# Two token blocks per matmul in the gated stage of a fused attention and feed-forward kernel

## The chip, the core and the metric

The kernel runs on one core of a Trainium2 chip. The metric is the device time of one execution, in microseconds (us), and a version's time is the median of its runs. The core has a matmul engine (TensorE, PE in the profile, with its weight loads under PEld), a vector engine (VectorE, DVE), a scalar engine (ScalarE, ACT), a general engine (GpSimd, POOL), and a sync engine (SyncE, SP) that here issues DMA transfers. Every engine works through its own list in order; semaphores tie the lists together.

## The reference

Attention on 2 x 768 tokens with 8 heads of 64, then a SoLU feed-forward network, then a gated one. The change lies in the last of them alone:

```python
def _moe2_ref(x, w_gate, w_val, w_out, rms_g):
    rms = np.sqrt(np.mean(x * x, axis=-1, keepdims=True) + 1e-06)
    xn = x / rms * rms_g
    g = xn @ w_gate
    silu = g * (1.0 / (1.0 + np.exp(-g)))
    val = xn @ w_val
    return (silu * val @ w_out).astype(np.float32)
```

There are 1536 tokens, 512 model columns and 1536 hidden columns.

## The kernel before

The first stage runs attention and the SoLU network tile by tile (12 tiles of 128 tokens) and is not touched. The second stage is the gated network. Its hidden columns go in 6 weight groups `j` of 256, its tokens in 3 blocks `b` of 512; one `one_step(j, b)` is one group times one block, s = 3j + b, so there are 18 steps, of which 9 (groups 2 to 4) run in a hardware loop. Every factor is kept as a rounded part `_hi` and a remainder `_lo`, and `product` (L467) makes three matmuls of each product, L468 to L470.

Within a step the gate and value products are formed together by a seven-product scheme (`P1` to `P7`). `widen(j, b, i)` (L1674) makes one of the seven: for each of two slices of 128 hidden columns and each of two contraction slices it calls `product`, so it issues 12 matmuls of 256 token columns, into the two halves of one PSUM bank. VectorE and ScalarE combine the products (`copy_1`, `gate_1`, `sum_u2`, `sum_w`, `sum_u3`, `val_2`, `val_1`, `gate_2`), apply SiLU and multiply (`gate_value`), and split the result into `act_hi` and `act_lo` (`round_act`, `split_act`). `narrow(j, b, i)` (L1706) multiplies that by the output weights: 6 matmuls of 512 columns for each of the 4 token tiles of a block, alternating between two PSUM banks, and `add_out` (L1369) adds each result to `out_acc`.

The order is written out by hand. In TensorE's list a step is P1, P2, P6, P5, P7, then output tiles 0 and 1 of the step before, then P4, P3, then output tiles 2 and 3 of the step before (L1767). The third step of a group also rounds and splits the weights of the next group (`round_w`, `split_w`); the output weights of a group are split in its second step (`round_down`, `split_down`, L1434). SyncE loads the next weights as soon as the last ones are split (`load_w`, `load_down`, L508 to L524). After the last step four output tiles remain (L1848), and each finished tile is stored (`store_out`, L526).

P4 uses the PSUM bank of P2, P3 that of P6, and P7 that of P1 (`product_ps`, L237), so `widen` waits for the readers of those banks: for P7 that `copy_1` of the same step has read P1, for P1 that `val_2` of the step before has read P7.

## Time and profile before

| what | value |
|---|---|
| median of 3 runs | 562.22 us (561.65 to 562.44) |
| the profiled execution | 561.54 us |
| its span, first to last instruction | 559.4 us |
| mean granted TensorE clock | 0.993 of full speed |
| TensorE matmul busy | 523.5 us, 94% of the span |
| VectorE busy | 440.4 us, 79% |
| ScalarE busy | 294.6 us, 53% |

The span is what the rows show; 2.1 us of the profiled execution lie around it. Lines of the timeline give start, duration, engine, source line, operation, what is written and read, and the size. Matmuls overlap in their pipeline, so the cost of one in a stream is the distance from its start to the next start, not its duration. The second stage's PSUM banks carry names that the first stage gave them: `scores_a` is P1 and P7, `scores_b` P2 and P4, `turned` P6 and P3, `mixed` P5, and `hidden` the output tiles.

### The profile page before, as it was taken

The numbers are of one execution on the slowest core, as the hardware profiler recorded it, in microseconds if no ns is written. First come the engines' busy times: TensorE is split into PE (matmuls) and PEld (weight loads), VectorE is DVE, ScalarE is ACT, GpSimd is POOL, SyncE is SP. The second block draws the span as 40 slices with busy tenths as digits, with TensorE's granted clock in tenths as the row PEclk, the third lists the DMA queues.
The fourth block names the chain that finished last, engine by engine and source line by source line (L and its number), as shares of the span: only waits on it lengthen the run. The fifth ranks groups of instructions, "written<-read, shape, count | busy, mean of one in ns | idle before, by whom it ended". The sixth has DMA issues, their size and how long they took to land.

```text
span 559.4 us, 10244 instructions
## 1 busy us (share of the span) xinstructions
PE 523.5 (94%) x3481; PEld 460.7 (82%) x3481; DVE 440.4 (79%) x955; ACT 294.6 (53%) x649; POOL 107.7 (19%) x192
## 2 busy tenths in 40 slices
PE   1775999999999999999999999999999999999997
PEld 1654778888778788877899999999999999999996
DVE  5778989888979987877879857877877787786666
ACT  3667666778787788767756531412432332141221
POOL 4530221041211131324423130030002004000000
PEclk9999899999999999999999999999999999999999
DMA  8666443465444354101030011021021002100013
GB/s 214 184 189 190 113 110 105 132 196 136 139 133 123 89 159 119 39 1 38 1 114 1 12 66 38 1 77 39 1 75 37 0 3 72 37 0 2 26 51 149
DMA packets 23715, 44.93 MB, mean 80 GB/s; under 512 B 2812, under 2 KB 8968, under 8 KB 23672
## 3 DMA queue, kind: packets, MB, share of 16 engines
q1 hardware_dynamic: 23360, 44.38, 26.7%
q8 instruction: 23, 0.38, 0.3%
q14 instruction: 20, 0.16, 0.1%
q10 hardware_dynamic: 312, 0.01, 0.0%
HBM read 39.13 MB, written 5.24 MB: 79 GB/s over the span
## 4 chain that ended last, share of the span: by engine, by line
PE 67%; DVE 18%; ACT 6%; issue 4%; POOL 2%; DMA 1%; ACTq 0%; DVEq 0%; SPq 0%
PE hidden L468 8%; PE hidden L469 8%; PE hidden L470 8%; PE scores_b L470 3%; PE scores_a L470 3%; PE scores_a L469 3%; PE scores_b L469 3%; PE scores_a L468 3%; PE scores_b L468 3%; PE turned L468 3%; PE turned L469 3%; PE turned L470 3%; PE turned L1576 2%; PE y_acc L468 2%; PE y_acc L470 2%
## 5 line engine op out<-in xcount | busy, mean ns | idle before, releaser
L860 ACT ACTIVATE acts<-gate 128x512 fp32r<-128x512 f32 x36 | 22.8, 632 | 117.7 <-DVE gate L1361 110.6
L469 PE MATMUL hidden<-down_lo,acts 128*128 128x512 f32 x144 | 56.6, 393 | 0.0
L470 PE MATMUL hidden<-down_hi,acts 128*128 128x512 f32 x144 | 56.5, 392 | 0.0
L468 PE MATMUL hidden<-down_hi,acts 128*128 128x512 f32 x144 | 56.3, 391 | 0.0
L1378 DVE TENSOR_TENSOR out_acc<-hidden,out_acc 128x512 f32<-128x512 f32 x60 | 41.4, 690 | 12.2 <-PE hidden L470 10.5
L748 ACT ACTIVATE probs_t<-turned 116x512 f32<-116x512 f32 x48 | 28.6, 596 | 40.9 <-PE turned L1576 40.8
L738 ACT ACTIVATE probs<-logits,neg_max 128x232 f32<-128x232 f32 x96 | 45.8, 483 | 5.6 <-DVE neg_max L1175 5.6
L468 PE MATMUL hidden<-in_hi,xt_hi 128*128 128x512 f32 x96 | 42.6, 444 | 5.6 <-DVE xt_lo L1198 3.0
L468 PE MATMUL scores_a<-yt_hi,w_hi 128*128 128x256 f32 x144 | 40.9, 284 | 0.0
L468 PE MATMUL turned<-yt_hi,w_hi 128*128 128x256 f32 x144 | 40.8, 284 | 0.0
L468 PE MATMUL scores_b<-yt_hi,w_hi 128*128 128x256 f32 x144 | 40.8, 283 | 0.0
L469 PE MATMUL scores_b<-yt_lo,w_hi 128*128 128x256 f32 x144 | 40.7, 283 | 0.0
L469 PE MATMUL scores_a<-yt_lo,w_hi 128*128 128x256 f32 x144 | 40.7, 283 | 0.0
L470 PE MATMUL scores_b<-yt_hi,w_lo 128*128 128x256 f32 x144 | 40.7, 283 | 0.0
L470 PE MATMUL scores_a<-yt_hi,w_lo 128*128 128x256 f32 x144 | 40.7, 283 | 0.0
L469 PE MATMUL turned<-yt_lo,w_hi 128*128 128x256 f32 x144 | 40.7, 283 | 0.0
L470 PE MATMUL turned<-yt_hi,w_lo 128*128 128x256 f32 x144 | 40.5, 281 | 0.0
L728 ACT ACTIVATE qk_hi<-qk_raw 128x720 fp32r<-128x720 f32 x48 | 38.3, 799 | 3.5 <-DMA qk_raw<-qk_pairs 2.7
L468 PE MATMUL y_acc<-out_hi,ln_hi 128*128 128x512 f32 x96 | 39.8, 414 | 0.0
L470 PE MATMUL hidden<-in_hi,xt_lo 128*128 128x512 f32 x96 | 38.9, 405 | 0.0
L469 PE MATMUL hidden<-in_lo,xt_hi 128*128 128x512 f32 x96 | 38.9, 405 | 0.0
L1576 PE MATMUL turned<-ident,probs 128*116 128x128 f32 x192 | 31.4, 289 | 7.1 <-ACT probs L738 7.1
(184 smaller groups left out, 1585.6 us busy)
## 6 DMA issues: line engine op xcount, KB each, us to landing
qk_raw<-qk_pairs SPq DMA_DIRECT2D x96, 180.0 KB, 3.2
v_in<-v_windows SPq DMA_DIRECT2D x12, 448.0 KB
w_raw<-w_gate SPq DMA_DIRECT2D x6, 512.0 KB, 3.7
w_raw<-w_val SPq DMA_DIRECT2D x6, 512.0 KB, 4.7
down_raw<-w_down SPq DMA_DIRECT2D x6, 512.0 KB, 3.6
out<-out_acc SPq DMA_DIRECT2D x12, 256.0 KB, 2.0
staging<-w_in SPq DMA_DIRECT2D x2, 1024.0 KB, 7.8
staging<-w_out SPq DMA_DIRECT2D x2, 1024.0 KB, 6.4
```

Of the source, the lines that this page charges most:

```text
L468: pe.matmul(acc, hi, other_hi, start=first, stop=False)
L469: pe.matmul(acc, hi, other_lo, start=False, stop=False)
L470: return pe.matmul(acc, lo, other_hi, start=False, stop=last)
L728: nc.scalar.activation(qk_hi[:, p % 2], qk_raw[:, p], ACT.Copy).then_inc(qk_rounded, 1)
L738: nc.scalar.activation(probs[:, p % 2, h], logits[:, 2 * (p % 2) + h], ACT.Exp, bias=neg_max[:, even, head:head + 1], scale=-1.0, accum_ou ...
L748: nc.scalar.activation(probs_t[:, p], turned[0:HALF, :], ACT.Copy).then_inc(probs_t_ready, 1)
L860: nc.scalar.activation(act_hi[:, half].rearrange("p f n -> p (f n)"), gate[:, half], ACT.Copy).then_inc(act_rounded, 1)
L1378: nc.vector.tensor_tensor(out_acc[:, 4 * b + i], o_ps[i % 2], out_acc[:, 4 * b + i], ALU.add).then_inc(out_added, 1)
L1576: ins = pe.transpose(turned[0:HALF, at:at + P], probs[:, p % 2, h, half * HALF:(half + 1) * HALF], ident[:])
```

## The change

From group 1 on, blocks 1 and 2 are multiplied together. Their factors lie in one tensor, `both_hi` and `both_lo`, 14336 bytes apart. A pair step takes one slice of 128 hidden columns and both blocks: each of the seven products becomes 6 matmuls of 512 columns, whose moving operand is two pieces of 256 columns. A group is then two pair steps (one for each slice of hidden columns) and a `SINGLE` step for block 0, done as before. Group 0 stays as it was. P4 and P3 of the later steps get PSUM banks of their own (`y_acc`, `turned_x`).

The output tiles of a pair need both pair steps, so `hosted` places them later: the third step of a group runs those of the pair's first half, the first step of the next group those of its second half, and the second step of the next group those of the single block. The second step of group 1 runs none, and after the last step eight output tiles remain in place of four. `round_down` and `split_down` go from the second step of a group to the third. The remaining edits carry the numbering of tiles and waits along. The diff, cut to its core:

```diff
...
+    SINGLE = 2
...
-            yt_hi[1] = sbuf(two, "yt1_hi", [P, PRODUCTS, 2, HALF_T], F32R)
...
-            yt_lo[1] = sbuf(two, "yt1_lo", [P, PRODUCTS, 2, HALF_T], F32R)
+            both_hi = sbuf(two, "both_hi", [P, 2, PRODUCTS, 2, HALF_T], F32R)
...
+            pair_act_hi = [sbuf(two, f"pair_act_hi_{half}", [P, 2, TOKENS], F32R) for half in range(2)]
+            pair_act_lo = [sbuf(two, "pair_act_lo_0", [P, 2, TOKENS], F32R)]
...
-            yt_hi[2] = sbuf(two, "yt2_hi", [P, PRODUCTS, 2, HALF_T], F32R)
...
-            yt_lo[2] = sbuf(two, "yt2_lo", [P, PRODUCTS, 2, HALF_T], F32R)
...
+            both_lo = sbuf(two, "both_lo", [P, 2, PRODUCTS, 2, HALF_T], F32R)
...
+            pair_act_lo.append(sbuf(two, "pair_act_lo_1", [P, 2, TOKENS], F32R))
+            for b in (1, 2):
+                yt_hi[b], yt_lo[b] = both_hi[:, b - 1], both_lo[:, b - 1]
...
-        product_ps = {P1: scores[0], P2: scores[1], P6: turned, P5: mixed, P7: scores[0], P4: scores[1], P3: turned}
+        first_ps = {P1: scores[0], P2: scores[1], P6: turned, P5: mixed, P7: scores[0], P4: scores[1], P3: turned}
+        later_ps = {**first_ps, P4: y_acc, P3: turned_x}
...
+        def product_ps(s, i):
+            return first_ps[i] if known(s) and s < blocks else later_ps[i]
+
+        def act_of(j, u, half):
+
+            if is_first(j) or u == SINGLE:
+                return [a[:, half].rearrange("p f n -> p (f n)") for a in (act_hi, act_lo)]
+            return [a[half][:, u] for a in (pair_act_hi, pair_act_lo)]
...
+        def tile_of(j, g, i):
+
+            if is_first(j):
+                return 4 * g + i
+            return i if g == SINGLE else 4 * (1 + i // 2) + 2 * g + i % 2
...
+        def hosted(j, u):
+
+            if is_first(j):
+                return (j, u - 1)
+            if known(j) and j == 1 and u < SINGLE:
+                return (0, blocks - 1) if u == 0 else None
+            return {0: (j - 1, 1), 1: (j - 1, SINGLE), SINGLE: (j, 0)}[u]
...
-                sp.dma_start(out_tiles[q], out_acc[:, q]).then_inc(out_stored, 16)
+                tt = tile_of(groups - 1, q // 4, q % 4)
+                sp.dma_start(out_tiles[tt], out_acc[:, tt]).then_inc(out_stored, 16)
...
                 nc.scalar.activation(gate[:, half], gate[:, half], ACT.Silu).then_inc(silu_ready, 1)
 
...
+            def round_act(j, u, half):
+                s = blocks * j + u
                 act.wait_ge(act_ready, 2 * s + half + 1)
-                if not (known(s) and s == 0):
-                    act.wait_ge(down_ready, 4 * s - (2 if half == 0 else 0))
-                nc.scalar.activation(act_hi[:, half].rearrange("p f n -> p (f n)"), gate[:, half], ACT.Copy
-                                     ).then_inc(act_rounded, 1)
+                if is_first(j):
+                    if u > 0:
+                        act.wait_ge(down_ready, 4 * s - (2 if half == 0 else 0))
+                elif u == SINGLE:
+                    act.wait_ge(down_ready, tiles * j)
+                elif not (known(j) and j == 1):
+                    act.wait_ge(down_ready, tiles * (j - 1) + 4 * (half + 1))
+                nc.scalar.activation(act_of(j, u, half)[0], gate[:, half], ACT.Copy).then_inc(act_rounded, 1)
 
...
                 ahead = more and b == blocks - 1
-                if b == 1:
+                if b == SINGLE and not is_first(j):
...
+                if b == 1 and i == P3:
+                    dve.wait_ge(ln_turned, N1 * tiles)
...
-            def split_act(s, half):
-                dve.wait_ge(act_rounded, 2 * s + half + 1)
...
+            def split_act(j, u, half):
+                dve.wait_ge(act_rounded, 2 * (blocks * j + u) + half + 1)
+                hi, lo = act_of(j, u, half)
+                nc.vector.tensor_tensor(lo, gate[:, half], hi.bitcast(F32), ALU.subtract).then_inc(act_split, 1)
...
+            def add_out(group, i):
+                if group is None or is_first(group[0]):
                     return
-                done = tiles * j + 4 * b + i
+                j, g = group
+                done = tiles * j + 4 * g + i
                 dve.wait_ge(down_ready, done + 1)
...
-                if known(j) and j == 1:
-                    dve.wait_ge(out_copied, 4 * b + i + 1)
-                else:
-                    dve.wait_ge(out_added, done - tiles + 1)
-                nc.vector.tensor_tensor(out_acc[:, 4 * b + i], o_ps[i % 2], out_acc[:, 4 * b + i], ALU.add
-                                        ).then_inc(out_added, 1)
+                dve.wait_ge(out_added, done - tiles + 1)
+                tt = tile_of(j, g, i)
+                nc.vector.tensor_tensor(out_acc[:, tt], o_ps[i % 2], out_acc[:, tt], ALU.add).then_inc(out_added, 1)
 
...
-                before = (j, b - 1) if b > 0 else (j - 1, blocks - 1)
-                split_act(s - 1, 1)
+                before = hosted(j, b)
+                split_act(*((j, b - 1) if b > 0 else (j - 1, blocks - 1)), 1)
...
-                if b == 1:
+                if b == SINGLE and not is_first(j):
                     split_down(j)
...
-            one_step(1, 0, True)
+            for b in range(SINGLE):
+                one_step(1, b, True)
             dve.wait_ge(out_copied, tiles)
             dve.sem_inc(out_added, tiles)
-            for b in range(1, blocks):
-                one_step(1, b, True)
+            one_step(1, SINGLE, True)
...
-            split_act(steps - 1, 1)
-            for i in range(4):
-                add_out(groups - 1, blocks - 1, i)
+            split_act(groups - 1, SINGLE, 1)
+            for g in (1, SINGLE):
+                for i in range(4):
+                    add_out((groups - 1, g), i)
...
-                if i == P2 and not first:
-                    pe.wait_ge(corner_added, CORNERS * (s - 1) + VAL_1)
-                if i == P6 and not first:
-                    pe.wait_ge(corner_added, CORNERS * (s - 1) + GATE_2)
...
+                early = known(s) and s <= blocks
...
+                    if i == P2:
+                        pe.wait_ge(corner_added, CORNERS * (s - 1) + (VAL_1 if early else GATE_1))
+                    if i == P6:
+                        pe.wait_ge(corner_added, CORNERS * (s - 1) + (GATE_2 if early else SUM_U2))
...
-                if i == P4:
-                    pe.wait_ge(corner_added, CORNERS * s + GATE_1)
-                if i == P3:
-                    pe.wait_ge(corner_added, CORNERS * s + SUM_U2)
...
+                        pe.wait_ge(corner_added, CORNERS * s + SUM_U2)
+                elif known(s) and s == blocks:
+                    if i == P4:
+                        pe.wait_ge(y_squared, tiles)
+                    if i == P3:
+                        pe.wait_ge(yt_scaled, tiles)
+                else:
+                    if i == P4:
+                        pe.wait_ge(corner_added, CORNERS * (s - 1) + VAL_1)
+                    if i == P3:
+                        pe.wait_ge(corner_added, CORNERS * (s - 1) + GATE_2)
+                if is_first(j) or b == SINGLE:
+                    at = b if is_first(j) else 0
+                    for f in range(2):
+                        cols, here = slice(f * P, (f + 1) * P), slice(f * HALF_T, (f + 1) * HALF_T)
+                        for k in range(2):
+                            ins = product(pe, product_ps(s, i)[:, here], w7_hi[:, i, k, cols], w7_lo[:, i, k, cols],
+                                          yt_hi[at][:, i, k], yt_lo[at][:, i, k], k == 0, k == 1)
+                else:
+                    cols = slice(b * P, (b + 1) * P)
+                    acc = product_ps(s, i)[:].rearrange("p (b n) -> p b n", b=2)
+                    for k in range(2):
+                        ins = product(pe, acc, w7_hi[:, i, k, cols], w7_lo[:, i, k, cols],
+                                      both_hi[:, :, i, k], both_lo[:, :, i, k], k == 0, k == 1)
+                ins.then_inc(product_ready, 1)
...
+            def narrow(group, i):
+                if group is None:
+                    return
+                j, g = group
+                n = 4 * (blocks * j + g) + i
+                if is_first(j) or g == SINGLE:
+                    half, cols = i // 2, slice(i % 2 * P, (i % 2 + 1) * P)
+                    pe.wait_ge(act_split, 2 * (blocks * j + g) + half + 1)
+                    hi, lo = act_hi[:, half], act_lo[:, half]
+                else:
+                    half, cols = g, slice(i * P, (i + 1) * P)
+                    pe.wait_ge(act_split, 2 * (blocks * j + 1) + half + 1)
+                    hi, lo = pair_act_hi[half], pair_act_lo[half]
+                if g == 0:
+                    pe.wait_ge(down_split, 2 * (j + 1))
+                if known(n) and n < 2:
+                    pe.wait_ge(ln_steps, LN_STEPS * (tiles - 1) + 2)
+                elif known(n) and n < tiles + 2:
+                    pe.wait_ge(out_copied, n - 1)
+                else:
+                    pe.wait_ge(out_added, n - 1)
...
+                    ins = product(pe, o_ps[i % 2], hi[:, f, cols], lo[:, f, cols],
                                   down_hi[:, f], down_lo[:, f], f == 0, f == 1)
...
-                before = (j, b - 1) if b > 0 else (j - 1, blocks - 1)
+                before = hosted(j, b)
...
-            for i in range(4):
-                narrow(groups - 1, blocks - 1, i)
+            for g in (1, SINGLE):
+                for i in range(4):
+                    narrow((groups - 1, g), i)
...
```

## Rows read from the trace of the kernel before

**Rows 1.** The page: busy time by engine, then matmul and granted clock in 40 slices
```profile
PE 523.5 (94%) x3481; PEld 460.7 (82%) x3481; DVE 440.4 (79%) x955; ACT 294.6 (53%) x649; POOL 107.7 (19%) x192
...
PE   1775999999999999999999999999999999999997
...
PEclk9999899999999999999999999999999999999999
```

**Rows 2.** Stretches: length; PE, PEld, DVE, ACT, POOL busy (count); clock, DMA share, GB/s
```profile
316.70:332.30 15.60, 15.60 (x109) 14.59 (x108) 8.97 (x13) 5.06 (x9) 5.17 (x4) 1.00 0.22 69
332.30:347.90 15.60, 15.60 (x110) 14.60 (x109) 10.74 (x17) 4.72 (x9) 0.00 (x0) 1.00 0.13 35
347.90:363.49 15.59, 15.59 (x110) 14.57 (x108) 12.77 (x21) 7.30 (x12) 0.00 (x0) 1.00 0.00 1
...
535.02:550.60 15.58, 15.58 (x109) 14.59 (x108) 9.99 (x16) 3.10 (x5) 0.00 (x0) 1.00 0.18 67
```

**Rows 3.** Timeline of TensorE in one step, at the boundaries of its parts
```profile
363.49 0.28 PE L468 MATMUL scores_a<-yt_hi,w_hi 128*128 128x256 f32 x1
...
363.73 0.30 PE L470 MATMUL scores_a<-yt_hi,w_lo 128*128 128x256 f32 x1
363.86 0.28 PE L468 MATMUL scores_a<-yt_hi,w_hi 128*128 128x256 f32 x1
...
364.93 0.28 PE L468 MATMUL scores_b<-yt_hi,w_hi 128*128 128x256 f32 x1
...
370.69 0.39 PE L468 MATMUL hidden<-down_hi,acts 128*128 128x512 f32 x1
...
373.45 0.28 PE L468 MATMUL scores_b<-yt_hi,w_hi 128*128 128x256 f32 x1
...
376.34 0.39 PE L468 MATMUL hidden<-down_hi,acts 128*128 128x512 f32 x1
```

**Rows 4.** Timeline of TensorE: 512-column matmuls of the first stage and at the end
```profile
277.20 0.40 PE L468 MATMUL y_acc<-out_hi,ln_hi 128*128 128x512 f32 x1
...
280.18 0.39 PE L469 MATMUL y_acc<-out_lo,ln_hi 128*128 128x512 f32 x1
...
551.99 0.39 PE L468 MATMUL hidden<-down_hi,acts 128*128 128x512 f32 x1
...
553.35 0.39 PE L468 MATMUL hidden<-down_hi,acts 128*128 128x512 f32 x1
...
555.85 0.39 PE L470 MATMUL hidden<-down_hi,acts 128*128 128x512 f32 x1
```

**Rows 5.** Timeline of VectorE, then ScalarE, across the end of a step
```profile
422.61 1.80 DVE L1361 TENSOR_TENSOR gate<-partial,gate 128x512 f32<-128x512 f32 x1
424.34 0.68 DVE L1355 TENSOR_TENSOR gate<-turned,partial 128x512 f32<-128x512 f32 x1
...
428.40 1.29 DVE L1319 TENSOR_TENSOR down_lo<-down_raw,down_hi 128x512 fp32r<-128x512 f32 x2
...
427.66 1.14 ACT L844 ACTIVATE down_hi<-down_raw 128x512 fp32r<-128x512 f32 x2
428.70 0.57 ACT L850 ACTIVATE partial<-scores_a 128x512 f32<-128x512 f32 x1
```

**Rows 6.** Idle time of VectorE, 300 to 550 us: who ended it, total, times, longest
```profile
DVE partial L1350 <- PE scores_b L470: 13.0, 15, 3.0
DVE gate L1325 <- PE scores_b L470: 9.4, 12, 1.5
```

**Rows 7.** Timeline of GpSimd: the last of a group's weight sums
```profile
422.58 1.29 POOL L710 TENSOR_TENSOR sums<-w_raw,sums 128x512 f32<-128x512 f32 x1
```

**Rows 8.** Timeline of VectorE at the end: last remainder, last addition
```profile
551.56 0.69 DVE L1365 TENSOR_TENSOR acts<-gate,acts 128x512 fp32r<-128x512 f32 x1
...
556.27 0.69 DVE L1378 TENSOR_TENSOR out_acc<-hidden,out_acc 128x512 f32<-128x512 f32 x1 [0.67 <-PE hidden L470]
```

**Rows 9.** DMA issues of 545 to 560 us: count, size of each, us to landing
```profile
out<-out_acc SPq DMA_DIRECT2D x7, 256.0 KB, 2.0
```

More of the change, by code:

```diff
@@ L933, in one_step @@
                     copy_out(after, 1)
-                round_act(s, 0)
+                round_act(j, b, 0)
                 take_silu(s, 1)
@@ L939, in one_step @@
                     copy_out(after, 2)
-                round_act(s, 1)
+                round_act(j, b, 1)
                 if after is not None:
@@ L984, in _ @@
             round_down(0)
-            round_act(0, 0)
+            round_act(0, 0, 0)
             copy_y(last, 1)
@@ L989, in _ @@
             copy_1(1)
-            round_act(0, 1)
+            round_act(0, 0, 1)
             round_y(2, 0)
@@ L1001, in _ @@
             round_y(2, 5)
-            round_act(1, 0)
+            round_act(0, 1, 0)
             round_y(2, 6)
@@ L1006, in _ @@
             copy_out(0, 3)
-            round_act(1, 1)
+            round_act(0, 1, 1)
             one_step(0, 2, True)
@@ L1679, in widen @@
                     pe.wait_ge(w2_split, PRODUCTS * j + i + 1)
-                first = known(s) and s == 0
-                if first and i == P1:
-                    pe.wait_ge(logits_ready, heads * tiles)
-                    pe.wait_ge(probs_t_ready, pairs * tiles)
-                    pe.wait_ge(x_ready, tiles)
-                if i == P1 and not first:
-                    pe.wait_ge(corner_added, CORNERS * (s - 1) + VAL_2)
-                if i == P2 and not first:
-                    pe.wait_ge(corner_added, CORNERS * (s - 1) + VAL_1)
@@ L1693, in widen @@
                 if i == P7:
                     pe.wait_ge(partial_copied, s + 1)
-                if i == P4:
-                    pe.wait_ge(corner_added, CORNERS * s + GATE_1)
-                if i == P3:
-                    pe.wait_ge(corner_added, CORNERS * s + SUM_U2)
-                for f in range(2):
-                    cols, here = slice(f * P, (f + 1) * P), slice(f * HALF_T, (f + 1) * HALF_T)
-                    for k in range(2):
-                        ins = product(pe, product_ps[i][:, here], w7_hi[:, i, k, cols], w7_lo[:, i, k, cols],
-                                      yt_hi[b][:, i, k], yt_lo[b][:, i, k], k == 0, k == 1)
@@ L1704, in widen @@
-                ins.then_inc(product_ready, 1)
-            def narrow(j, b, i):
-                s = blocks * j + b
-                half, cols = i // 2, slice(i % 2 * P, (i % 2 + 1) * P)
-                pe.wait_ge(act_split, 2 * s + half + 1)
-                if b == 0:
-                    pe.wait_ge(down_split, 2 * (j + 1))
-                if known(s) and s == 0 and i < 2:
-                    pe.wait_ge(ln_steps, LN_STEPS * (tiles - 1) + 2)
-                elif known(s) and 4 * s + i < tiles + 2:
-                    pe.wait_ge(out_copied, 4 * s + i - 1)
-                else:
-                    pe.wait_ge(out_added, 4 * s + i - 1)
-                for f in range(2):
-                    ins = product(pe, o_ps[i % 2], act_hi[:, half, f, cols], act_lo[:, half, f, cols],
+                if known(s) and s < blocks:
+                    if i == P4:
+                        pe.wait_ge(corner_added, CORNERS * s + GATE_1)
+                    if i == P3:
[6 more added lines that the diff above has]
+                else:
+                    if i == P4:
+                        pe.wait_ge(corner_added, CORNERS * (s - 1) + VAL_1)
+                    if i == P3:
+                        pe.wait_ge(corner_added, CORNERS * (s - 1) + GATE_2)
```

73 lines of the change are left out of this document (37 added, 36 removed).

## The prediction

> **What bounds the kernel now.** I read the page first. TensorE is busy for 94% of the span, and in the 40 slices its row stands at 9 from the fifth slice to the one before the last, with the clock row at 9 beside it, so almost everywhere the higher of its two levels, 2.4 GHz, is granted [rows 1]. A busy share alone doesn't make a bound, so I cut the second stage into its steps. In the fourth, fifth, sixth and eighteenth step TensorE's busy time equals the length of the stretch, 15.60 of 15.60 us and the like, while VectorE has 9.0 to 12.8 us of work and ScalarE 3.1 to 7.3 [rows 2]. The waits say the same from the other side: VectorE's longest idle times end with a product from TensorE [rows 6]. So here TensorE never stands, and the time of a step is the sum of what its matmuls take. The reader should then ask for start-to-start distances, because the durations (0.28 and 0.39 us) overlap.
>
> **The matmuls.** One product of 12 matmuls with 256 columns runs from 363.49 to 364.93, 1.44 us or 0.120 us each; the five products P1 to P7 run from 363.49 to 370.69, 7.20 us, again 1.44 each [rows 3]. Two output tiles, 12 matmuls of 512 columns, run from 370.69 to 373.45, 2.76 us or 0.230 us each [rows 3]. Twice 0.120 is 0.240: a pair of 256-column matmuls costs 0.010 us more than one with 512 columns. That isn't peculiar to the output tiles: in the first stage 13 distances between 277.20 and 280.18 make 0.229 us, and at the end 17 between 551.99 and 555.85 make 0.227 [rows 4].
>
> The change swaps 12 x 0.120 = 1.44 us for 6 x 0.230 = 1.38 us in each product of a pair step, so 0.06 us each. There are 7 products in a step, 2 pair steps in a group and 5 groups (1 to 5): 70 products, 420 wide matmuls in place of 840, and 70 x 0.06 = 4.2 us. All of it lies on the path, since TensorE has no idle time in which to lose it. The bounds: at the end-of-run distance of 0.227 a product takes 1.36 us and the gain is 5.5 us; below, a wide matmul whose moving operand lies in two pieces is shown by no row, as every moving operand before is one run of columns. The nearest row for a piece on its own is the 256-column matmul, 0.120, which makes 0.240 for two and no gain; the longest distance within a product is 0.13 (363.73 to 363.86) [rows 3], which makes 0.26 and a loss of 0.12 us a product, 8.4 us. I take 0.230, because the 512-column rows agree to 0.003 us over three sets of operands, and because a piece still brings 256 columns in a row.
>
> The weight loads halve with the matmuls. PEld is busy for 14.6 of 15.6 us [rows 2] but beside the matmuls, so what they free is no time.
>
> Here a rule speaks for a smaller gain. The Trainium skill, "TensorE: Matmul & The Clock Gate", section "Wait — 56ns, not 53.3ns?", gives the distance of warm matmuls as columns over 2.4 GHz plus a fixed 2.5 ns or so, however many columns. By it 420 saved matmuls would return 420 x 2.5 ns = 1.05 us, an estimate from that page. The rows above differ from it: 0.120 and 0.230 us stand against 0.109 and 0.216, and the surplus per matmul saved is 10 ns, not 2.5; the rows decide, and the rule stands beside the second rival.
>
> **The waits of the products.** P4 and P3 no longer wait for readers of the same step, and P2 and P6 wait for earlier readers than before. TensorE stands nowhere before, so this returns nothing. P7 still waits for `copy_1` and P1 for `val_2`; the latter I cost below.
>
> **The moved output tiles.** Their count is unchanged, so they cost TensorE the same 1.38 us each. A tile now waits for remainders made a step or more earlier, except at the end. The price sits in the second step of group 1, which has none: 7 x 1.38 = 9.7 us instead of 15.6. VectorE has 17 operations there in the step as it stands, 10.74 us, of which the four additions and the two of `split_down` go, so some 7 us of work fit into 9.7 [rows 2]. The tight place is the next step, which brings `round_down` on ScalarE ahead of `copy_1`. Before, the run from `gate_2` (424.34) over SiLU, multiply, `round_act` and `round_down` to the end of `copy_1` (428.70 + 0.57) took 4.93 us [rows 5]. A reader starts about 0.19 us after the last column (555.85 + 0.23 against 556.27) [rows 4, 8]. So `copy_1` ends 5.1 us after the short step, and P7 wants it at 4 x 1.44 = 5.76 us. A margin of 0.6 us: nothing. If the multiply before `gate_2` takes 1.80 us as in that row and not the usual 0.69 [rows 5], P7 comes 0.5 us late, once. `val_2` needs P7 plus two additions of about 0.7 us, while P4 and P3 give it 2.76 us before P1 of the next step: no stall.
>
> **The moved split of the output weights.** `split_down` (1.29 us) enters the third step, which already holds the splits of the next weights: 12.77 + 1.29 = 14.1 us of VectorE work in 15.6 us [rows 2, 5]. `round_down` (1.14 us) waits there for the last output tile of the previous group, which ends just as the step begins, so it is done before P1 is. Behind it on ScalarE stands `copy_1`, which isn't wanted before P7. VectorE runs late by a few additions at the end of that step, but P1 to P7 of the next wait for weights split several microseconds before and the pair steps lose two operations. On SyncE `load_down` of the next group waits one step longer, and behind it stands `load_w`; that one waits for the first step of the next group in any case, so it isn't delayed. GpSimd's sums of those weights end at 423.87 [rows 7], in the first step of group 3 (the seventh of 15.59 us after 316.70, from 410.2 on) and over one step ahead of their use in the third. All of it costs nothing; if the cover failed, the whole of 1.29 + 1.14 us would fall on each of 4 or 5 groups, 10 to 12 us, but `copy_1` would have to come over 3 us later first (it can begin 1.5 us into the step and need not before 5.2).
>
> **The end.** The last remainder is ready at 552.25 (551.56 + 0.69) and the tiles that use its half begin at 553.35 [rows 4, 8], so no gap is there to close. With eight tiles behind the last product its cover grows by four tiles, 5.5 us, which returns nothing. Ten stores in place of six come 1.36 us apart; they land within 2.0 us of their issue [rows 9], and the six show no queue. The new wait in `split_y` is covered: `split_ln`, ahead of it in VectorE's list, needs the same transposes.
>
> **Sum.** -4.2 us on TensorE, 0 for the rest. On the profiled execution's own 561.54 us this makes 557.3; the median of the runs lies 0.7 us above it, so I forecast 562.2 - 4.2 = 558.0 us.
>
> **The rivals.**
> Slower: each piece of a two-piece operand starts up afresh at the longest distance seen, 0.13 us. Then a wide matmul takes 0.26 us, each product 1.56, and the kernel 562.2 + 8.4 = 570.6 us. The place is every pair product; it decides from a distance of 0.240 us on. For it: no row shows such an operand. Against it: it would have to cost more than two separate matmuls do. The Trainium skill, "SBUF — State Buffer", section "Door 1: The DMA port swizzle (why `[64,N]` ≈ `[32,N]`)", ties the loss of strided reads to leaving a 16-byte line, and a piece here is a kilobyte long; no run here shows it, and it lowers this chance.
> Nothing returns: the surplus belongs to columns or pieces rather than to matmuls, so a wide one takes 0.240 us and the time stays 562.2. Against it stand the three rates of 0.227 to 0.230 [rows 3, 4]. The Trainium skill's rule above ("TensorE: Matmul & The Clock Gate") would make it 561.2, which a measurement could hardly tell from this.
> A stall in the short step: P7 waits 0.5 to 2 us for `copy_1`, and the kernel ends at 558.5 to 560.0.
> More returns: the wide products run at the 0.227 of the quiet end, 556.7.
>
> **How the numbers follow.** Forecast 0.70, more 0.06, a stall 0.06, nothing 0.10, slower 0.08. The range takes in the forecast, most of the case above it and the stall: 556.6 to 560.4. A measurement of this kernel tells 0.2%, about 1.1 us, from no change. Faster by more than that: 0.70 + 0.06 + 0.06 = 0.82; the same 0.10; slower 0.08.
>
> **What the profile of the changed kernel would show.** Pair products as 6 matmuls 0.230 us apart, 1.38 us each, and pair steps of 15.2 us where a step was 15.6; the third steps unchanged; no idle TensorE in the step after the short one; a span of about 555.2 us with the same end behind the last matmul. I'm wrong if the distance in pair products is 0.235 us or more, if TensorE's busy time falls below the length of a step, or if P7 there begins with a wait for `copy_1`.

## The result and the profile after

The changed kernel takes 559.11 us (median; 558.49 to 559.78). Beside it the kernel before ran at 562.22 us (561.61 to 562.96): a ratio of 0.9945, 95% interval 0.993 to 0.996. The forecast was 558.0 us, so the sign is right and the gain is 3.1 us in place of 4.2. The profiled execution took 559.78 us, with a span of 557.8 us.

The page of the kernel after: busy time by engine, then matmuls and granted clock in 40 slices.

```profile
PE 521.1 (93%) x3061; PEld 439.8 (79%) x3061; DVE 438.6 (79%) x955; ACT 294.1 (53%) x649; POOL 108.7 (19%) x192
...
PE   1766899999989999999999999999999999999997
...
PEclk9998799999999999999999999999999999999999
```

Beside [rows 1] there are 420 matmuls and weight loads fewer. Matmul time fell by 2.4 us, weight loads by 20.9; the span fell by 1.6 us (559.4 to 557.8), so the saved weight loads aren't in it. The stretches of the kernel after come next (columns as in [rows 2]): two pair steps with the short step and a third step between them.

```profile
318.34:333.56 15.22, 15.22 (x67) 12.38 (x66) 8.86 (x13) 5.58 (x11) 5.70 (x4) 1.00 0.22 71
333.56:343.27 9.71, 9.71 (x43) 7.88 (x42) 5.07 (x8) 2.31 (x4) 0.00 (x0) 1.00 0.00 0
343.27:358.84 15.57, 15.57 (x110) 14.58 (x108) 14.57 (x25) 9.12 (x16) 0.00 (x0) 1.00 0.10 35
358.84:374.14 15.30, 15.30 (x68) 12.39 (x66) 11.47 (x18) 3.02 (x5) 5.51 (x4) 1.00 0.21 70
```

TensorE is busy for the whole of each stretch, the short one too, and the granted clock is 1.00 throughout (the higher level). So in these stretches all of the gain has to be in what matmuls cost. TensorE's timeline at the boundaries of the parts (columns as in [rows 3]):

```profile
318.34 0.39 PE L494 MATMUL scores_a<-both_hi,w_hi 128*128 128x512 f32 x1
...
325.27 0.40 PE L494 MATMUL hidden<-down_hi,acts 128*128 128x512 f32 x1
...
328.03 0.39 PE L494 MATMUL y_acc<-both_hi,w_hi 128*128 128x512 f32 x1
...
365.77 0.40 PE L494 MATMUL hidden<-down_hi,pair_act_hi 128*128 128x512 f32 x1
...
368.57 0.39 PE L494 MATMUL y_acc<-both_hi,w_hi 128*128 128x512 f32 x1
...
554.25 0.39 PE L496 MATMUL hidden<-down_hi,acts 128*128 128x512 f32 x1
```

Five wide products take 325.27 - 318.34 = 6.93 us, 1.386 each, where [rows 3] had 7.20 for five narrow ones (1.440). Two output tiles take 2.76 us as before, but the two from 365.77 on take 2.80. Behind the last matmul lie 557.8 - 554.25 = 3.55 us, as before.

For what follows I need a finer measure than the median. **The stage** is the time from the first product of group 1 to the start of the last matmul: 554.25 - 318.34 = 235.91 us after, 555.85 - 316.70 = 239.15 us before. Executions differ mostly ahead of it. The stage itself repeats: after, hi_one_piece and shared_banks have the same matmuls and nearly the same operand places, and each has 235.91 us, the last two on different chips, while the time ahead of the stage differs among the three by 1.6 us. The stage is read from one execution of each kernel; it splits into the 105 products of groups 1 to 5 and the output tiles. The kernel before was run again beside each, with medians of 561.87 to 562.22 us, and every ratio below is taken to those runs.

| kernel | median, us | products | tiles | stage |
|---|---|---|---|---|
| before | 562.22 | 151.18 | 87.97 | 239.15 |
| after | 559.11 | 147.54 | 88.37 | 235.91 |
| layout_alone | 558.97 | 149.26 | 87.35 | 236.61 |
| pair_256_wide | 559.37 | 149.35 | 87.99 | 237.34 |
| hi_one_piece | 558.76 | 147.54 | 88.37 | 235.91 |
| lo_places_swapped | 557.60 (one execution) | 147.47 | 88.18 | 235.65 |
| shared_banks | 558.17 (one execution) | 147.54 | 88.37 | 235.91 |
| apart_32_bytes | 559.04 | 148.35 | 88.09 | 236.44 |
| apart_all_blocks | 560.34 | 149.29 | 88.20 | 237.50 |
| after_apart | 558.64 | 147.54 | 87.75 | 235.29 |
| apart_64_bytes | 559.63 | 148.30 | 88.41 | 236.70 |
| moved_64_only | 557.63 | 147.06 | 88.34 | 235.39 |
| weights_apart | 560.95 | 148.64 | 89.42 | 238.06 |
| after_moved_64 | 557.01 | 146.23 | 88.48 | 234.71 |

One of the eleven executions of weights_apart took 2106.2 us, and its median is that of the other ten (561.09 with it).

From before to after the stage fell by 3.24 us: 3.64 less in the products, 0.40 more in the output tiles.

### The profile page after: what moved, and what is told of

Its sections match the earlier page's. It is cut to its first block, busy times and chain, and to the rows that moved or that the text cites. A ratio compares the mean times of both kernels' runs of the same rounds, so it can differ in the third digit from the quotient of the medians.

```text
span 557.8 us, 9398 instructions
## 1 busy us (share of the span) xinstructions
PE 521.1 (93%) x3061; PEld 439.8 (79%) x3061; DVE 438.6 (79%) x955; ACT 294.1 (53%) x649; POOL 108.7 (19%) x192
## 4 chain that ended last, share of the span: by engine, by line
PE 67%; DVE 18%; ACT 7%; issue 4%; POOL 2%; DMA 1%; ACTq 0%; DVEq 0%; SPq 0%
PE hidden L494 8%; PE hidden L495 8%; PE hidden L496 8%; PE y_acc L494 3%; PE y_acc L496 3%; PE y_acc L495 3%; PE scores_a L494 3%; PE scores_a L495 3%; PE scores_a L496 3%; PE turned L1609 2%; DVE k_lo L1188 2%; DVE ln_lo L1282 2%; ACT probs L765 2%; PE mixed L1624 2%; PE scores_b L494 2%
## 5 line engine op out<-in xcount | busy, mean ns | idle before, releaser
L496 PE MATMUL y_acc<-out_hi,ln_lo 128*128 128x512 f32 x96 | 37.7, 393 | 0.0
L495 PE MATMUL y_acc<-out_lo,ln_hi 128*128 128x512 f32 x96 | 37.6, 391 | 0.0
L1609 PEld LDWEIGHTS turned<-ident,probs 128*116 128x116 f32 x192 | 24.8, 144 | 15.8 <-ACT probs L765 9.8
L1188 DVE TENSOR_TENSOR k_lo<-qk_raw,qk_hi 128x464 fp32r<-128x464 f32 x48 | 31.3, 653 | 6.0 <-ACT qk_hi L755 5.8
L882 ACT ACTIVATE gate<-gate 128x512 f32<-128x512 f32 x36 | 22.8, 632 | 18.1 <-DVE gate L1360 16.5
L496 PE MATMUL hidden<-down_hi,pair_act_lo 128*128 128x512 f32 x80 | 31.5, 394 | 0.0
L495 PE MATMUL hidden<-down_lo,pair_act_hi 128*128 128x512 f32 x80 | 31.5, 394 | 0.0
L494 PE MATMUL hidden<-down_hi,pair_act_hi 128*128 128x512 f32 x80 | 31.4, 393 | 0.0
L1208 DVE CUSTOM_DVE_ANT_0 logits<-scores_a,bias 128x232 f32<-128x232 f32 x48 | 18.9, 393 | 12.5 <-PE scores_b L1597 12.2
L494 PEld LDWEIGHTS hidden<-in_hi,xt_hi 128*128 128x128 f32 x96 | 19.0, 198 | 10.8 <-DVE xt_lo L1231 5.3
```

The costliest lines, as they stand in the source:

```text
L494: pe.matmul(acc, hi, other_hi, start=first, stop=False)
L495: pe.matmul(acc, hi, other_lo, start=False, stop=False)
L496: return pe.matmul(acc, lo, other_hi, start=False, stop=last)
L882: nc.scalar.activation(gate[:, half], gate[:, half], ACT.Silu).then_inc(silu_ready, 1)
L1188: nc.vector.tensor_tensor(k_lo[:, p % 2], qk_raw[:, p, 0:KEYS], hi[:, 0:KEYS], ALU.subtract)
L1208: nc.vector.tensor_tensor_reduce(logits[:, 2 * (p % 2) + h], scores[h][:, 0:WIN], b, -S_SCALE, 3.0e38, ALU.add, ALU.min, neg_max[:, even, ...
```

## First question: width or place?

One thing in the trace of after doesn't fit the prediction. Group 0 is multiplied as before, in matmuls of 256 columns, and only the places of blocks 1 and 2 in memory have changed. Yet a product there takes 307.11 - 305.70 = 1.41 us and not 1.44:

```profile
305.70 0.28 PE L494 MATMUL turned<-both_hi,w_hi 128*128 128x256 f32 x1
...
307.11 0.28 PE L494 MATMUL mixed<-both_hi,w_hi 128*128 128x256 f32 x1
```

So there are two theories: W, the gain comes from wide matmuls, as predicted; L, it comes from where the operands lie. The first two kernels do one without the other.

**layout_alone**: the kernel before, with the places of after for blocks 1 and 2 (the first stage's sums move along, and one wait of VectorE is added for them).

```diff
-            yt_hi[1] = sbuf(two, "yt1_hi", [P, PRODUCTS, 2, HALF_T], F32R)
...
+            both_hi = sbuf(two, "both_hi", [P, 2, PRODUCTS, 2, HALF_T], F32R)
...
+            both_lo = sbuf(two, "both_lo", [P, 2, PRODUCTS, 2, HALF_T], F32R)
+            for b in (1, 2):
+                yt_hi[b], yt_lo[b] = both_hi[:, b - 1], both_lo[:, b - 1]
```

> The kernel before, with one thing of the change: the factors of blocks 1 and 2 lie where the change puts them (both rounded parts in one place, both remainders in another); every matmul is as before. Theory W (width): a 256-column matmul costs 0.120 us wherever its operands lie, a product 1.440 us, so the time is that of before, 562.2 us. Rival L (place): in the profile after, the 256-column products of blocks 1 and 2 in group 0 took 1.410 us and not 1.440, so the new place alone lowers a product of these blocks by 0.03 us; 14 products in each of groups 1 to 5 make 2.1 us, those of group 0 another 0.4, and the time is 559.7 to 560.1 us.

Measured: 558.97 us, ratio 0.9948 (0.9934 to 0.9963). TensorE's timeline in a step of block 1, then in one of block 0, whose places are those of before:

```profile
332.28 0.28 PE L466 MATMUL scores_a<-both_hi,w_hi 128*128 128x256 f32 x1
...
339.34 0.40 PE L466 MATMUL hidden<-down_hi,acts 128*128 128x512 f32 x1
...
342.06 0.28 PE L466 MATMUL scores_b<-both_hi,w_hi 128*128 128x256 f32 x1
...
362.94 0.28 PE L466 MATMUL scores_a<-yt_hi,w_hi 128*128 128x256 f32 x1
...
370.15 0.39 PE L466 MATMUL hidden<-down_hi,acts 128*128 128x512 f32 x1
```

Block 1: 7.06 us for five products, 1.412 each. Block 0: 7.21 us by these lines, 1.44 each as in before. The same instructions at the same width differ by 2% with the place of their operands, and the tiles behind the quick ones are quicker too (2.72 us, where those of the same step took 2.75). Without one wide matmul this kernel is as quick as after. L's mechanism holds, and W's 562.2 does not; the time lies 0.7 us below L's range, which had nothing for the tiles (0.62 in the stage).

**pair_256_wide**: after, with each wide matmul as two of 256 columns.

```diff
-                    for k in range(2):
-                        ins = product(pe, acc, w7_hi[:, i, k, cols], w7_lo[:, i, k, cols],
-                                      both_hi[:, :, i, k], both_lo[:, :, i, k], k == 0, k == 1)
+                    for e in range(2):
+                        for k in range(2):
+                            ins = product(pe, acc[:, e], w7_hi[:, i, k, cols], w7_lo[:, i, k, cols],
+                                          both_hi[:, e, i, k], both_lo[:, e, i, k], k == 0, k == 1)
```

> The changed kernel, with each wide matmul of a pair step split into two of 256 columns; order, places, banks and waits as changed. Theory W: a product goes from 1.387 back to 1.440 us, 70 of them 3.7 us, and the time is 559.1 + 3.7 = 562.8 us. Rival L: with the new places a product of 256-column matmuls takes 1.410 us, so the width itself is worth 70 x 0.023 = 1.6 us, and the time is 560.7 us.

Measured: 559.37 us, ratio 0.9959 (0.9944 to 0.9973), below what either theory gave and nearer to L's; the intervals of this kernel, of layout_alone and of after overlap. Five of its products, and then two output tiles:

```profile
331.70 0.28 PE L494 MATMUL scores_a<-both_hi,w_hi 128*128 128x256 f32 x1
...
338.77 0.28 PE L494 MATMUL y_acc<-both_hi,w_hi 128*128 128x256 f32 x1
...
379.74 0.40 PE L494 MATMUL hidden<-down_hi,acts 128*128 128x512 f32 x1
...
382.46 0.28 PE L494 MATMUL y_acc<-both_hi,w_hi 128*128 128x256 f32 x1
```

7.07 us, 1.414 each. So width gives 1.414 - 1.386 = 0.028 us a product here, not 0.06, and part of it goes back: the tiles from 379.74 take 2.72 us, those of the same step in after 2.76. The stage resolves it: places alone -2.54 us (239.15 to 236.61), the rest of the change without width, that is its order, its banks and its places for the pair's activations, +0.73 (to 237.34, nearly all in the tiles), width on top -1.43 (to 235.91: -1.81 in products, +0.38 in tiles). The sum is -3.24; it is a split in this order of steps, and no kernel here has width in the old places. In the medians width is worth 0.3 us, which isn't told from nothing.

## The two disputed costs of the prediction, and the place of a remainder

**hi_one_piece**: after, with the two blocks side by side within each product in `both_hi`, so that two of three moving operands are one run of 512 columns.

```diff
-            both_hi = sbuf(two, "both_hi", [P, 2, PRODUCTS, 2, HALF_T], F32R)
+            both_hi = sbuf(two, "both_hi", [P, PRODUCTS, 2, 2, HALF_T], F32R)
```

> The changed kernel, with the rounded parts of blocks 1 and 2 laid side by side, so that two of the three wide matmuls of a product read one run of 512 columns; the third still reads two pieces. If two pieces cost something, the distance of the one-piece matmuls falls from 0.231 us to the 0.227 of the quiet end, a product from 1.387 to about 1.37, and 70 of them give 1.1 us: 558.0 us. If pieces cost nothing, the distances stay and the time is 559.1 us, within 0.4.

Measured: 558.76 us, ratio 0.9939 (0.9926 to 0.9953), against 0.9945 for after. Five products:

```profile
333.55 0.39 PE L494 MATMUL scores_a<-both_hi,w_hi 128*128 128x512 f32 x1
...
340.49 0.40 PE L494 MATMUL y_acc<-both_hi,w_hi 128*128 128x512 f32 x1
```

6.94 us, 1.388 each, and the stage is 235.91, as in after to the hundredth. A second piece costs nothing. The pieces of `both_hi` also moved here, by whole multiples of 1024 bytes, and no rate changed with it.

**shared_banks**: after, with P4 and P3 back in the banks of P2 and P6 and waiting for their readers.

```diff
-        later_ps = {**first_ps, P4: y_acc, P3: turned_x}
+        later_ps = first_ps
```

> The changed kernel, with P4 and P3 of all steps back in the banks of P2 and P6, and the waits of before for them. The prediction costs the separate banks at nothing: TensorE stands in no step, and the time is 559.1 us within 0.8. If the banks of their own carry the short step of group 1, P2 or P6 of the step behind it waits and a gap of up to 1 us stands there.

Measured: 558.17 us in one execution, 0.9 below 559.1 where 0.8 was allowed; the stage is 235.91 again, so that lies ahead of it. The stretch of the step behind the short one, where such a wait would bite first:

```profile
341.67:357.24 15.57, 15.57 (x110) 14.58 (x109) 14.57 (x25) 9.12 (x16) 0.00 (x0) 1.00 0.11 35
```

TensorE is busy for 15.57 of 15.57 us, as in after, and for all 9.71 us of the short step too. The separate banks return nothing, as predicted.

**lo_places_swapped**: in after, the output tiles of a pair's second half are slower (2.80 us) than those of its first half (2.76). Their remainders, `pair_act_lo_1` and `pair_act_lo_0`, lie in different regions; here they change places.

```diff
-            pair_act_lo = [sbuf(two, "pair_act_lo_0", [P, 2, TOKENS], F32R)]
+            pair_act_lo = [None, sbuf(two, "pair_act_lo_1", [P, 2, TOKENS], F32R)]
...
-            pair_act_lo.append(sbuf(two, "pair_act_lo_1", [P, 2, TOKENS], F32R))
+            pair_act_lo[0] = sbuf(two, "pair_act_lo_0", [P, 2, TOKENS], F32R)
```

> The changed kernel, with the places of the two remainder tensors of the pair's activations exchanged. In the profile after, two output tiles of a pair's second half took 2.794 us and of its first half 2.758. If the place of the remainder is the cause, the first half now takes 2.79 and the second 2.76; if it is the order or what runs beside them, nothing moves. The total stays at 559.1 us either way, within 0.3.

Measured: 557.60 us in one execution, 1.5 below the expected 559.1; the stage, 235.65, is only 0.26 shorter, and the rest lies ahead of it. Two tiles of the first half, then two of the second:

```profile
348.71 0.40 PE L494 MATMUL hidden<-down_hi,pair_act_hi 128*128 128x512 f32 x1
...
351.50 0.28 PE L494 MATMUL y_acc<-yt_hi,w_hi 128*128 128x256 f32 x1
...
364.10 0.40 PE L494 MATMUL hidden<-down_hi,pair_act_hi 128*128 128x512 f32 x1
...
366.86 0.39 PE L494 MATMUL y_acc<-both_hi,w_hi 128*128 128x512 f32 x1
```

Now the first half takes 2.79 us (2.78 in the later groups) and the second 2.76. The slow rate went with the place. Here the operand whose place counts is the stationary one (a remainder of the activations is loaded as weights), so place matters to weights as well.

## Second question: which place?

In before the two parts of every factor lie 14336 bytes apart, a multiple of 64. In after, those of blocks 1 and 2 lie 133728 bytes apart: 32 over a multiple of 64. Theory A takes that remainder for the cause; its rival G, that the parts lie in different regions.

**apart_32_bytes**: before, with 32 unused bytes between the parts of block 1 and of block 2 and 32 behind them (and the first stage's sums beside them moved along).

```diff
+            sbuf(two, "apart_1", [P, 8])
             yt_lo[1] = sbuf(two, "yt1_lo", [P, PRODUCTS, 2, HALF_T], F32R)
+            sbuf(two, "back_1", [P, 8])
...
+            sbuf(two, "apart_2", [P, 8])
             yt_lo[2] = sbuf(two, "yt2_lo", [P, PRODUCTS, 2, HALF_T], F32R)
+            sbuf(two, "back_2", [P, 8])
```

> The kernel before, with 32 unused bytes between the rounded part and the remainder of block 1 and of block 2, and 32 behind them; nothing else moves by anything but a multiple of 64 bytes. The kernel with the new places alone took 558.97 us, with its products at 1.410 us in blocks 1 and 2. There the two parts lie 133728 bytes apart, before 14336. Theory A (alignment): what counts is the offset modulo 64, equal before (14336 is a multiple of 64) and 32 apart there; then 32 bytes do the same, products of blocks 1 and 2 take 1.410 us and the time is about 559.0 us. Rival G (region): the two parts have to lie far apart; then nothing moves, products take 1.440 us and the time is 561.9 us.

Measured: 559.04 us, ratio 0.9957 (0.9945 to 0.9969). Steps of block 1 and block 2 of group 1 and of block 0 of group 2, and the two output tiles in the last:

```profile
332.07 0.28 PE L474 MATMUL scores_a<-yt_hi,w_hi 128*128 128x256 f32 x1
...
339.20 0.39 PE L474 MATMUL hidden<-down_hi,acts 128*128 128x512 f32 x1
...
347.58 0.28 PE L474 MATMUL scores_a<-yt_hi,w_hi 128*128 128x256 f32 x1
...
354.64 0.39 PE L474 MATMUL hidden<-down_hi,acts 128*128 128x512 f32 x1
...
362.98 0.28 PE L474 MATMUL scores_a<-yt_hi,w_hi 128*128 128x256 f32 x1
...
369.98 0.40 PE L474 MATMUL hidden<-down_hi,acts 128*128 128x512 f32 x1
...
372.73 0.28 PE L474 MATMUL scores_b<-yt_hi,w_hi 128*128 128x256 f32 x1
```

1.426, 1.412 and 1.400 us a product. The time is A's to the tenth, and G, by which nothing moves, is out. But blocks 1 and 2, which A had at 1.410, stand at 1.426 and 1.412, and block 0, whose parts weren't touched, fell furthest, from 1.44 to 1.400; of its products' operands only the weights had moved, by 64 bytes. That already speaks against A.

**apart_all_blocks**: the same for block 0 too, which moves block 2's parts by 64 bytes. 

> As the kernel with 32 bytes between the parts of blocks 1 and 2, and the same for block 0. Theory A: all three blocks' products take 1.410 us; one and a half times the 2.9 us that two blocks gave, so about 557.5 us, faster than the changed kernel without a single wide matmul. Rival G: 561.9 us.

Measured: 560.34 us, ratio 0.9971 (0.996 to 0.9983): worse than with two blocks, and a miss by 2.8 us.

**after_apart**: after, with 32 bytes between block 0's parts and 32 in front of `pair_act_lo_1`; `both_lo` moves by 64 bytes with it. 

> The changed kernel, with 32 bytes between the two parts of block 0 and 32 in front of the remainder of the pair's second half. Theory A: the 256-column products of the third steps go from 1.440 to 1.410 us (42 with group 0, 1.3 us), the output tiles of the second half from 2.794 to 2.758 a pair (0.35 us) and those behind the faster products gain a little, so about 557.2 us. Rival G: 559.1 us.

Measured: 558.64 us, ratio 0.994 (0.9927 to 0.9953), stage 235.29. Block 0's products fell to 1.427, not to 1.41, and the wide ones rose to 1.393. Another miss: A has the wrong rule, or not all of it.

What was missing is a control. The next two kernels keep everything else where apart_32_bytes has it and change only the split of the 64 bytes.

**moved_64_only**: 0 between the parts, 64 behind, so that the weights, the activations and `out_acc` move, and the moving operands of the products stay as in before.

```diff
             yt_lo[1] = sbuf(two, "yt1_lo", [P, PRODUCTS, 2, HALF_T], F32R)
+            sbuf(two, "back_1", [P, 16])
...
             yt_lo[2] = sbuf(two, "yt2_lo", [P, PRODUCTS, 2, HALF_T], F32R)
+            sbuf(two, "back_2", [P, 16])
```

> The kernel before with 64 unused bytes behind the remainders of blocks 1 and 2 and none between the parts: everything else lies exactly where apart_32_bytes has it, and the two parts of every factor are 14336 bytes apart as in the kernel before. If the gain comes from the 32 bytes between the parts: 562 us, products of 1.440 us throughout. If it comes from what moved by 64 bytes (output weights, product weights, activations): 559 us, as apart_32_bytes. Block 0's products, which fell to 1.427 there without their own parts moving, should stand at 1.427 here by either.

**apart_64_bytes**: 64 between, 0 behind. 

> The kernel before with 64 unused bytes between the parts of blocks 1 and 2, nothing behind: again everything else lies where apart_32_bytes has it, but the two parts are apart by a multiple of 64 bytes. If it is the remainder by 64 bytes that counts: 562 us, products of 1.440. If any distance other than 14336 does: 559 us, products of 1.400 to 1.413.

Measured: moved_64_only 557.63 us, ratio 0.9926 (0.9913 to 0.9939); apart_64_bytes 559.63 us, ratio 0.9961 (0.9949 to 0.9973). A falls on both: no part is off a multiple of 64, and the kernel with nothing between the parts has a median 1.5 us below that of after. The expectation for moved_64_only speaks of block 0 at 1.427; the steps that stood there in apart_32_bytes are block 1's, and block 0 stood at 1.400. moved_64_only in a step of block 1 of group 1, one of block 0 of group 2 with its two tiles, and one of block 1 of group 2:

```profile
331.86 0.28 PE L470 MATMUL scores_a<-yt_hi,w_hi 128*128 128x256 f32 x1
...
338.66 0.39 PE L470 MATMUL hidden<-down_hi,acts 128*128 128x512 f32 x1
...
341.44 0.28 PE L470 MATMUL scores_b<-yt_hi,w_hi 128*128 128x256 f32 x1
...
344.26 0.39 PE L470 MATMUL hidden<-down_hi,acts 128*128 128x512 f32 x1
...
362.38 0.28 PE L470 MATMUL scores_a<-yt_hi,w_hi 128*128 128x256 f32 x1
...
369.39 0.40 PE L470 MATMUL hidden<-down_hi,acts 128*128 128x512 f32 x1
...
372.16 0.28 PE L470 MATMUL scores_b<-yt_hi,w_hi 128*128 128x256 f32 x1
...
377.74 0.28 PE L470 MATMUL scores_a<-yt_hi,w_hi 128*128 128x256 f32 x1
...
384.81 0.39 PE L470 MATMUL hidden<-down_hi,acts 128*128 128x512 f32 x1
...
388.96 0.28 PE L470 MATMUL turned<-yt_hi,w_hi 128*128 128x256 f32 x1
...
390.32 0.39 PE L470 MATMUL hidden<-down_hi,acts 128*128 128x512 f32 x1
```

Block 0 is the control that was wanted: the operands of its products lie in the same places in apart_32_bytes, moved_64_only and apart_64_bytes, and it takes 1.40 us a product in all three. Of these operands only the weights have moved against before, by 64 bytes, and the product fell by 0.04 us. The place of the moving remainder seems to count as well: block 2, with the same weights, takes 1.400 us with nothing between its parts and 1.413 with 32 or 64 bytes. With products quicker than in apart_32_bytes in blocks 1 and 2, moved_64_only came out 1.4 us below its expected 559.

Block 1 shows more. In group 1 its first five products take 1.360 us each and the two behind the output tiles 1.41; in group 2 the first five take 1.414 and the last (388.96 to 390.32) 1.36. Tensors, places and width are the same, and the granted clock is 1.00 in both steps. A stretch of products keeps one rate, and an interruption by output tiles can change it. The two tiles in block 0's step say the same: their operands lie in the same places in apart_32_bytes and moved_64_only, and they take 2.75 us in one (369.98 to 372.73) and 2.77 in the other (369.39 to 372.16). So place alone doesn't set the rate. What ran on TensorE before is the nearest candidate; what the other engines do at that moment is shifted too, and no kernel here separates the two.

**weights_apart**: before, with 32 bytes between the rounded product weights and their remainders, and 32 behind.

```diff
+            sbuf(two, "apart_w", [P, 8])
             w7_lo = sbuf(two, "w7_lo", [P, PRODUCTS, 2, FF], F32R)
+            sbuf(two, "back_w", [P, 8])
```

> The kernel before with 32 unused bytes between the rounded weights and their remainders, and 32 behind; the moving operands stay in their places. If it is the place of the moving operand that counts: 562 us, products of 1.440 us. If the weight loads count in the same way (each matmul loads one of the two parts first): 558 to 560 us, with products of 1.40 to 1.42 in all three blocks.

Measured: 560.95 us, ratio 0.9978 (0.9969 to 0.9987). A step of block 2 and the two tiles in it:

```profile
348.85 0.28 PE L470 MATMUL scores_a<-yt_hi,w_hi 128*128 128x256 f32 x1
...
355.91 0.40 PE L470 MATMUL hidden<-down_hi,acts 128*128 128x512 f32 x1
...
358.71 0.28 PE L470 MATMUL scores_b<-yt_hi,w_hi 128*128 128x256 f32 x1
```

Products fell to 1.412 in this block, and to 1.413 and 1.420 in blocks 0 and 1, as the second theory had it, though no moving operand moved. Its time, 558 to 560 us, was missed by 1 us: the tiles rose from 2.76 to 2.80 us, and in the stage they gave back 1.45 of 2.54 us. One shift helps one kind of matmul and hurts another.

**after_moved_64**: after, with the 64 bytes of moved_64_only behind `both_hi` and behind `both_lo`. 

> The changed kernel with the same 64 unused bytes that took the kernel before to 557.63 us in moved_64_only: the weights, the activations and the additions' tensor lie 64 bytes further, the moving operands of the products stay. If what the places give and what the width gives add up, the 35 single products fall by about 0.04 us each and those of group 0 by 0.02: 559.1 - 1.4 - 0.4 = 557.3 us; with wide products at 0.227 a matmul (1.36 in place of 1.387) another 1.9 less, 555.4. If the 64 bytes only matter to narrow matmuls in the old places, the time stays at 559.1. If the change's own places stand in their way, it is over 559.5.

Measured: 557.01 us (556.85 to 557.94), ratio 0.9912 (0.9898 to 0.9926): the quickest of all, 2.1 us below after. Wide products, then narrow ones of block 0:

```profile
357.17 0.39 PE L496 MATMUL scores_a<-both_hi,w_hi 128*128 128x512 f32 x1
...
358.54 0.40 PE L496 MATMUL scores_b<-both_hi,w_hi 128*128 128x512 f32 x1
...
359.94 0.40 PE L496 MATMUL turned<-both_hi,w_hi 128*128 128x512 f32 x1
...
364.09 0.39 PE L496 MATMUL hidden<-down_hi,pair_act_hi 128*128 128x512 f32 x1
...
387.71 0.28 PE L496 MATMUL scores_a<-yt_hi,w_hi 128*128 128x256 f32 x1
...
394.72 0.40 PE L496 MATMUL hidden<-down_hi,pair_act_hi 128*128 128x512 f32 x1
```

Wide products alternate between about 1.37 and 1.40 (five take 6.92 us, 1.384 each), narrow ones take 1.402 on average. The time is that of the first case, but not by its terms alone: group 0's products stand at 1.440 here, 0.03 above those of after. Against moved_64_only, the quickest layout found for the kernel before, the median is 0.62 us lower, the stage 0.68, and the ratios' intervals overlap. That is the fairest price found for the change's idea.

## Why the prediction came out as it did

**The bound.** Right. TensorE is busy for the whole length of every stretch shown, the clock doesn't change there, and the stage's gains and losses all lie in distances between matmuls.

**The sum.** The time fell in the range, but in good part by luck: the places that the edit brought along happened to be quicker ones. The step that failed is the one that took 0.120 us for a property of a 256-column matmul and read the surplus of 0.010 us as a cost for each matmul. The wide product is near the forecast (1.387 for 1.38; over 70 of them that is 0.5 us of the miss). The 1.44 it replaces was a property of the places in before: the same narrow matmuls take 1.412 in layout_alone, and 1.36 to 1.44 over the kernels here. That the 512-column rate agreed "over three sets of operands" to 0.003 us said nothing on the 256-column rate, which I had read in one layout. In the stage, the -4.2 us is -3.64 in the products, of which places would have given half without any widening (151.18 to 149.26 in layout_alone). The other miss is +0.40 in output tiles that I had put at nothing. With tiles and all, places alone give -2.54 of the stage's -3.24 us, and width on top of them -1.43 where I had -4.2. None of my signs of being wrong could show this: the wide distance (0.231 us) and the busy TensorE are what the prediction wanted, and only a kernel like layout_alone tells the two causes apart.

**The rival that came nearest** is the second, "the surplus belongs to columns or pieces". Its mechanism was wrong too, but it had the point that fewer matmuls needn't be less time. I named no rival in which the gain comes from a side effect of the edit. The edit moved tensors, and I costed every operation that moved in time and none that moved in memory.

The Trainium skill, "TensorE: Matmul & The Clock Gate", section "Wait — 56ns, not 53.3ns?", gives a fixed surplus of about 2.5 ns per matmul over columns / 2.4 GHz. The runs of this kernel, where each matmul has a weight load of its own, disagree: over 256/2.4 = 106.7 ns, 12 matmuls in 1.360 to 1.440 us have a surplus of 7 to 13 ns each, and it isn't fixed. The Trainium skill, "SBUF — State Buffer", section "Who interferes with whom", gives TensorE two independent read ports, for moving operands and for weights. That names no effect of the operands' places; the runs show one (block 0's 1.44 us fell to 1.40 with its weights 64 bytes further), and no run here shows what the delay is.

**The slower rival** (a restart for each piece, 570.6 us) is out: a wide product takes 1.387 us and not 1.56, and hi_one_piece has the products of after to a hundredth.

**Waits and banks.** Right: shared_banks has the same stage.

**The short step.** Right, with more room than forecast. I put the end of `copy_1` at 5.1 us into the next step. ScalarE's `copy_1` in the kernel after, right behind `round_down`, and the start of P7 on TensorE:

```profile
347.25 0.57 ACT L878 ACTIVATE partial<-scores_a 128x512 f32<-128x512 f32 x1
...
349.02 0.29 PE L494 MATMUL scores_a<-yt_hi,w_hi 128*128 128x256 f32 x1
```

`copy_1` ends at 347.82, 4.55 us after 343.27, and P7 starts 1.2 us later without having waited. The multiply ahead of it took 0.69 us and not 1.80, the usual case, as I had supposed.

**Moved splits, tiles and the end.** Right: VectorE has 14.57 us of work in the third step (forecast 14.1 of 15.6), no TensorE time was lost there, and the end behind the last matmul is 3.55 us in both.

**What stays open.** Which address bits, of which operands, set the rate. No simple rule fits: parts 32 off a multiple of 64 gave 1.41 to 1.427 us, parts on a multiple gave 1.360 to 1.440, and one set of addresses gave two rates in one execution. What beside place sets it, the stream before or the other engines, is open too. Nor was the delay itself seen, only its effect on distances.

## What to carry to other kernels

Before you credit a change with a gain of a per cent on an engine without idle time, build the kernel that has only its side effects (its tensor places, its order), and a control that moves things without doing it. A rate read from one layout is a rate of that layout: ask for it at a second place before you multiply it by 840. And where TensorE is the bound, a few unused bytes between tensors are a cheap thing to vary: 64 of them behind two tensors gave 4.4 us here, more than the change did.

## What was unexpected of the hardware

The distance between matmuls of one shape at one clock depends on where the operands lie in SBUF, though not on that alone, by up to 6% in all: 12 matmuls of 256 columns took 1.360, 1.400, 1.413, 1.427 or 1.440 us, and 12 of 512 columns took 2.72 to 2.80. These values lie about 0.013 us or a multiple of it apart (a few others, as 1.393 and 1.420, don't) and persist over whole stretches, so they look like a repeating pattern into which the stream settles, and not like noise; that is a guess from the numbers. Moving the stationary operand alone is enough (lo_places_swapped, weights_apart), and the same addresses can show two values in one execution (moved_64_only). A moving operand in two pieces of 256 columns costs no more than one of 512.
